# Attention, a gated MLP and a spatial gating MLP in one program: w_out rounded by casting transfers of GpSimd, and the first chunk re-sequenced

**Profiler page.** The page is one execution under the profiler, slowest core; times in us unless marked ns, Lnnn a source line. Parts: engine busy times, 40 slices in busy tenths (PEclk is TensorE's granted clock), DMA queues, the critical chain, the costliest instruction groups (busy, mean ns, idle before and its releaser), DMA issues.

```text
span 500.3 us, 9375 instructions
## 1 busy us (share of the span) xinstructions
PE 483.5 (97%) x3801; PEld 434.5 (87%) x3801; DVE 271.2 (54%) x481; ACT 250.2 (50%) x657; POOL 88.1 (18%) x152
## 2 busy tenths in 40 slices
PE   7898699999999999999999999999999999999997
PEld 5698599888888888888899989989998999989996
DVE  3679954797549865596369544833054503450130
ACT  3889653876438743784078374244213521261212
POOL 2672112231223223132012110000000100010000
PEclk9999799999999999999999999999999999999999
DMA  8951053013310322002300600001000110002002
GB/s 324 392 191 44 27 184 108 0 43 106 108 43 0 106 59 71 0 13 76 144 2 1 203 0 1 1 0 72 25 1 2 46 50 1 1 0 96 1 0 96
DMA packets 13439, 33.03 MB, mean 66 GB/s; under 512 B 1362, under 2 KB 1362, under 8 KB 13396
## 3 DMA queue, kind: packets, MB, share of 16 engines
q1 hardware_dynamic: 13396, 32.43, 18.5%
HBM read 27.71 MB, written 4.72 MB: 65 GB/s over the span
## 4 chain that ended last, share of the span: by engine, by line
PE 84%; ACT 6%; DVE 6%; issue 2%; POOL 1%; POOLq 0%; ACTq 0%; DVEq 0%
PE dense L440 44%; PE pt_ps L440 9%; PE score L440 9%; PE pt_ps L664 6%; PE score L664 6%; PE dense L512 4%; PE pt_ps L489 3%; PE score L475 3%; ACT vp L717 2%; DVE tmp L973 1%; POOL ident L1299 1%; PE score L462 1%; DVE prob_t L944 1%; DVE negmax L916 1%; DVE qk L1102 1%
## 5 line engine op out<-in xcount | busy, mean ns | idle before, releaser
L440 PE MATMUL dense<-ar,wr 128*128 128x512 f32 (+2 forms) x456 | 99.9, 374 | 2.6 <-DVE wr L950 2.6
L440 PE MATMUL dense<-xr,wr 128*128 128x512 f32 (+2 forms) x480 | 101.4, 371 | 0.2 <-DVE xr L935 0.2
L440 PEld LDWEIGHTS dense<-xr,wr 128*128 128x128 f32 x480 | 87.8, 188 | 12.8 <-DVE xr L935 0.4
L440 PEld LDWEIGHTS dense<-ar,wr 128*128 128x128 f32 x456 | 82.4, 188 | 14.2 <-DVE wr L950 3.1
L973 DVE SCALAR_TENSOR_TENSOR tmp<-tmp,taps 128x512 f32<-128x512 f32 (+2 forms) x80 | 57.3, 718 | 22.9 <-ACT tmp L767 21.4
L440 PE MATMUL dense<-wr,xr 128*128 128x512 f32 x216 | 49.7, 390 | 0.0
L717 ACT ACTIVATE vp<-score,bias 128x128 f32<-128x128 f32 x128 | 44.9, 381 | 9.5 <-DVE bias L920 9.3
L1223 POOL TENSOR_TENSOR vp<-vp,recip 128x1024 f32<-128x1024 f32 x16 | 30.7, 1918 | 98.1 <-DVE recip L929 98.1
L440 PEld LDWEIGHTS dense<-wr,xr 128*128 128x128 f32 x216 | 40.4, 188 | 8.2
L759 ACT ACTIVATE tmp<-dense 128x512 f32<-128x512 f32 (+2 forms) x40 | 21.9, 548 | 32.5 <-PE dense L440 32.5
L1299 POOL TENSOR_TENSOR ident<-ident,minus_half 128x1 f32<-128x1 f32 x18 | 9.9, 548 | 151.6 <-DVE ident L1092 151.6
(11 more groups left out here) (114 smaller groups left out, 712.1 us busy)
## 6 DMA issues: line engine op xcount, KB each, us to landing
vp<-v_rows SPq DMA_DIRECT2D x32, 256.0 KB, 4.0
qk<-qk_steps SPq DMA_DIRECT2D x10, 768.0 KB, 4.4
out_t<-vp SPq DMA_DIRECT2D x16, 288.0 KB, 2.1
x2keep<-w_in SPq DMA_DIRECT2D x2, 1024.0 KB, 9.8
qk<-w_in SPq DMA_DIRECT2D x1, 2048.0 KB, 9.5
qk<-qk_steps SPq DMA_DIRECT2D x3, 512.0 KB, 4.9
x2keep<-w_out SPq DMA_DIRECT2D x1, 1280.0 KB, 13.4
vp<-w_spatial_t SPq DMA_DIRECT2D x1, 1152.0 KB
```

The source lines that it names most:

```text
L440: last = mm(dst, stationary(a, t), moving(c, t), start=(t == 0 and n == 0), stop=(t == of - 1 and n == 2))
```

**Starting point.**

| what | value |
|---|---|
| median time | 501.73 us |
| profiled execution: time, span | 502.16 us, 500.3 us |
| busy share: PE, VectorE, ScalarE, GpSimd | 97%, 54%, 50%, 18% |
| granted clock of TensorE over 50 to 60 us, 60 to 70 us (elsewhere 1.00) | 0.85, 0.81 |
| first product with w_in starts, second chunk's first product starts | 26.52 us, 84.02 us |
| last two up tiles done, fifth exponentials (n = 4) on ScalarE | 44.39 us, 28.70 to 31.45 us |
| ScalarE's loads of a function table in the first chunk | 33.80 us and 53.53 us, 1.28 us each |
| exponentials n = 5, first to last | 54.82 to 57.57 us |

**Task.**

```python
# 1. attention, causal window of 64 keys: B=4, H=8, S=576, D=64
scores = where(mask, scale * q @ k.T, -1e9)
attn   = softmax(scores) @ v                 # -> x, (4, 576, 512)
# 2. MLP with a 3-tap convolution along the sequence, d_ff = 1024
h      = relu(x @ w_in)
x2     = (h * sigmoid(conv3(h))) @ w_out     # (4, 576, 512)
# 3. MLP with a spatial gate
u, v   = split(relu(x2 @ w_in2))
out    = (u * (w_spatial @ layernorm(v) + b_spatial)) @ w_out2
```

**Change tried.** ScalarE no longer makes the high part of w_out: GpSimd issues two transfers that read w_out from memory and write it in type fp32r (tiles 0 to 4 after `normalise(2)`, tiles 5 to 7 after `normalise(4)`). VectorE makes the high part of the first half of w_in (four pieces) and the low part of w_out in another order; scores, maximum and exponentials of step 4 are moved forward; a one-column sigmoid stands before `up` on ScalarE; and the first portion of the first chunk gets twelve pieces, two of them ahead of the transposes.

```diff
-        SHARES = [[6, 8, 9, 9], [13, 6, 5, 8], [13, 6, 5, 8], [13, 11, 8]]
+        SHARES = [[12, 8, 6, 6], [13, 6, 5, 8], [13, 6, 5, 8], [13, 11, 8]]
 ...
# TensorE
             transposes(2)
-            warm(4, dense[:, 0, :])
+            scores(4)
             values(2)
-            scores(4)
 ...
-                    early = 0 if n + 2 < DOUBLES or n + 1 == DOUBLES else share // 2
+                    early = 2 if n == RAMP + 1 else 0 if n + 2 < DOUBLES or n + 1 == DOUBLES else share // 2
 ...
# ScalarE
-            def split_out(t):
-                act.wait_ge(out_loaded[0 if t < OUT_A else 1], 16)
-                nc.scalar.activation(wout[0][:, t, :], raw_out(t), ACT.Copy).then_inc(split_hi_out, 1)
 ...
-                    if c == 0 and 3 <= f < 7:
-                        split_out(f - 3)
             exponentials(2)
             x_high(0)
-            for i in range(4):
-                split_in(i)
+            exponentials(3)
             x_high(1)
-            exponentials(3)
-            x_high(2)
             for i in range(4, 8):
                 split_in(i)
+            x_high(2)
             exponentials(4)
+            act.wait_ge(consts, 1)
+            nc.scalar.activation(table_hint, minus_half[:, :], ACT.Sigmoid)
 ...
-                    if n == RAMP:
-                        for t in range(4, FT):
-                            split_out(t)
 ...
# VectorE
+            def split_in(i):
+                dve.wait_ge(in_loaded[i // KT], 16)
+                vec.tensor_scalar(in_piece(win[0], i), in_piece(raw_in, i), 1.0, None, ALU.mult
+                                  ).then_inc(split_hi_in, 1)
             def out_low(t):
-                dve.wait_ge(split_hi_out, t + 1)
+                dve.wait_ge(out_loaded[0 if t < OUT_A else 1], 16)
+                dve.wait_ge(out_hi_loaded[0 if t < OUT_A else 1], 16)
 ...
-                    if c == 0 and f in (6, 7):
-                        out_low(f - 6)
+                    if c == 0 and 5 <= f < 8:
+                        out_low(f - 5)
 ...
             copy_transposed(1)
+            for i in range(KT):
+                split_in(i)
+            reciprocals(3)
             copy_transposed(2)
             x_low(1)
-            reciprocals(3)
+            softmax_maximum(4)
             x_low(2)
-            softmax_maximum(4)
+            reciprocals(4)
             copy_transposed(3)
-            reciprocals(4)
 ...
+                    if n == RAMP:
+                        out_low(3)
                     x_low(n)
 ...
                     if n == RAMP:
-                        out_low(2)
-                        out_low(3)
+                        out_low(4)
 ...
# GpSimd
             normalise(1)
             normalise(2)
+            pl.dma_start(wout[0][:, 0:OUT_A, :], w_out_t[:, 0:OUT_A, :]).then_inc(out_hi_loaded[0], 16)
             for i in range(4):
                 in_low(i)
 ...
             normalise(4)
+            pl.dma_start(wout[0][:, OUT_A:FT, :], w_out_t[:, OUT_A:FT, :]).then_inc(out_hi_loaded[1], 16)
```

More of the change, by code:

```diff
@@ L165, in program @@
         minus_half = sb("minus_half", [P, 1], F32)
+        table_hint = sb("table_hint", [P, 1], F32)[:, :]
         dense = pb("dense", [P, 4, 512])
@@ L191, in program @@
         split_hi_in = sem("split_hi_in")
-        split_hi_out = sem("split_hi_out")
+        split_hi_late = sem("split_hi_late")
+        out_hi_loaded = [sem(f"out_hi_loaded{i}") for i in range(2)]
         split_lo_in = sem("split_lo_in")
@@ L733, in split_in @@
                 act.wait_ge(in_loaded[i // KT], 16)
-                nc.scalar.activation(in_piece(win[0], i), in_piece(raw_in, i), ACT.Copy).then_inc(split_hi_in, 1)
-            def split_out(t):
-                act.wait_ge(out_loaded[0 if t < OUT_A else 1], 16)
-                nc.scalar.activation(wout[0][:, t, :], raw_out(t), ACT.Copy).then_inc(split_hi_out, 1)
+                nc.scalar.activation(in_piece(win[0], i), in_piece(raw_in, i), ACT.Copy).then_inc(split_hi_late, 1)
             def gate_high(c, f):
@@ L1047, in _ @@
                     if n == RAMP:
-                        for t in range(4, FT):
+                        for t in range(5, FT):
                             out_low(t)
@@ L1226, in in_low @@
             def in_low(i):
-                pool.wait_ge(split_hi_in, i + 1)
+                if i < KT:
+                    pool.wait_ge(split_hi_in, i + 1)
+                else:
+                    pool.wait_ge(split_hi_late, i - KT + 1)
                 pl.tensor_tensor(in_piece(win[1], i), in_piece(raw_in, i), in_piece(win[0], i).bitcast(F32),
@@ L1262, in carries @@
                 save_carry(c, FT - 1)
+            w_out_t = w_out.rearrange("(t p) n -> p t n", p=P)
             normalise(1)
             normalise(2)
+            pl.dma_start(wout[0][:, 0:OUT_A, :], w_out_t[:, 0:OUT_A, :]).then_inc(out_hi_loaded[0], 16)
             for i in range(4):
```

**Forecast.** TensorE bounds the kernel (97% busy). Waits of 6.4 us plus about 2.8 us of lower clock allow at most about 9.2 us; with about 0.3 us lost at the start, a gain of about 8 us: 494.0 us, range 492.2 to 497.5.

**Outcome.** Run time stayed within half a per cent, up by 0.26%.

The changed kernel takes 502.62 us (median of 20 runs, 502.02 to 503.76) against 501.32 us for the kernel before beside it: a ratio of 1.0026, 95% interval 1.0020 to 1.0032. It is a quarter of a per cent slower, where 494 us was forecast. The two profiled executions lie closer than the medians (502.31 us with a span of 500.5 us, against 502.16 and 500.3).

The account below looks back on a forecast made before the run.

Parts of the forecast that it names:

- three waits of TensorE: Around the first portion of the product with w_out: 1.66, 0.89 and 3.84 us, forecast to shrink to under 1 us.
- 2.8 us lost at a lower clock: Behind the last wait, clock 0.81 to 0.85: scores, values and transposes lose about 2.8 us; the clock should stay up.
- slip of about 0.3 us at the start: GpSimd's low parts of w_in slip behind a transfer's issue; the product with w_in, at 26.52 us, may slip 0.3 us.
- the risk on the slower side: Issuing casting transfers holds GpSimd many microseconds, product with w_in about 10 us late, clock falls: about 504 us; chance 0.05.
- 3.3 us that later portions no longer carry: Six more pieces in the first portion, 18 matmuls of about 0.18 us, give TensorE work and relieve later portions.
- maximum of step 5: On VectorE in the first chunk: reached near 49 instead of 52.02 us, so exponentials 5 end near 54, not 57.6.
- 4.00 us of the first four taps: Stretch in the chain behind the waits where four taps took 4.00 us; the table load was to leave it.

**Why the prediction was wrong.**

The prediction was 494.0 us, 8 us faster. It had found three waits of TensorE around the first portion of the product with w_out, 6.4 us, and 2.8 us lost at a lower clock behind them, and expected nearly all of it back for a slip of about 0.3 us at the start. The kernel became 0.26% slower: 502.62 us against 501.32.

**The main cause of the outcome: the start slipped by 5.55 us, not 0.3.** The step that failed is this price of the start. It counted only GpSimd's issue of a transfer, and left out the four roundings of w_in that the change gives to VectorE, and what they meet there. In the changed kernel the third of them takes 3.32 us instead of 0.42, because VectorE is kept out while GpSimd subtracts to make the low parts of w_in, and an addition on eight elements behind it takes 1.22 us. The transposed copy that TensorE waits for comes 2.8 us late. The other 0.9 us of the later start come from the maximum of step 4 and its scaling (1.24 us beside GpSimd), which the new order puts ahead of the last input of the product. TensorE stands idle, its granted clock falls to 0.50, and the 84 matmuls behind the first tile of the product with w_in start at 35.07 instead of 29.52 us (3.71 us later start, 1.84 us for twelve matmuls at the lower clock).

That GpSimd beside VectorE is the cause was shown by one added wait: with GpSimd starting its low parts only after all four roundings, the roundings take 1.72 us together, the product with w_in starts at 27.52 us at full clock, and the kernel takes 499.62 instead of 502.62 us. With the whole order ahead of the product put back and the rest of the change kept it takes 499.34 us. The change also drops four extra matmuls (`warm`) ahead of the product; the kernel with the added wait has none either, and its clock stays at 1.00.

**It is not the casting transfers.** The prediction saw the risk on the slower side in their issue holding GpSimd for many microseconds. The issue took 1.25 us, and without the transfers the start stayed late and the time was 504.35 us.

**It is not the roundings as such.** With them back on ScalarE the kernel still took 502.91 us: now an addition on eight elements waited 2.93 us behind GpSimd in the same place, ahead of the same copy. In both kernels GpSimd keeps out an operation of VectorE that stands ahead of the copy, whichever it is.

This agrees in kind with the Trainium skill, page "SBUF — State Buffer", section "Who interferes with whom": VectorE and GpSimd share a pair of ports, held exclusively, and the loser is fully blocked. The page says that the holder keeps the pair for the whole instruction; in these traces VectorE sometimes waited over several instructions, 2.93 us against instructions of about 1.24 us issued back to back, and the measurement decides.

**Behind the start the gain was 5.2 us, not 8, mainly because two new waits opened.** From the 84 matmuls to the second chunk the changed kernel needs 49.33 us, before 54.50. The three waits and the lower clock went nearly as forecast. But TensorE now waits 1.20 us for the exponentials of step 6 and 1.14 us for the copy of the first output tile, 2.34 us that the kernel before did not have; both stand, at 1.20 to 1.89 and 1.13 to 1.15 us, in every variant with this sharing of pieces. Where they come from is read from the rows and the kernel; no run tests it.
- The 1.20 us follow the second portion, which has eight pieces in both kernels (the two pieces that the change puts ahead of the transposes stand in this portion, and not in the first, as the description of the change has it). So no piece had been taken from there. Before, TensorE needed 10.22 us from the scores of step 6 to those of step 7, about 2.8 us of them lost to the lower clock. The exponentials of step 6 end 8.6 us after these scores begin (9.2 before), and TensorE at full clock is there first. So part of the 2.8 us that were counted for the clock could not be won.
- The 1.14 us stand ahead of the 25th of the 32 pieces, which needs the copy of the first output tile. With six pieces moved into the first portion this piece falls into the third portion and no longer into the fourth, while VectorE still makes the copy behind the exponentials of step 7. The six pieces were counted as 3.3 us that later portions no longer carry, without the wait that opens there.

**A repaired start alone would not have brought the 8 us.** In the kernel with the added wait the same stretch takes 51.05 us, a gain of 3.45. The maximum of step 5 on VectorE, forecast near 49 us, came there at 52.54, after 52.02 before. The prediction read the 4.00 us of the first four taps as the cost of a table load beside them. In the kernel before, one of the four takes 2.16 us, beside GpSimd's scaling of the probabilities of step 4, and the others about 0.62:

```profile
32.80 2.16 DVE L973 SCALAR_TENSOR_TENSOR tmp<-tmp,taps 128x384 f32<-128x384 f32 x1 [0.23 <-ACT tmp L767]
...
32.65 1.90 POOL L1223 TENSOR_TENSOR vp<-vp,recip 128x1024 f32<-128x1024 f32 x1 [0.34 <-DVE recip L929]
```

So moving the exponentials and the table load forward was not enough: with the added wait the first two taps took 1.51 and 2.13 us beside GpSimd. They took 0.62 each when GpSimd's second four subtractions were replaced by shorter memsets, so that it was done earlier, and the maximum then came at 50.73 us. In the changed kernel itself the maximum came at 55.40, but 20.33 us behind the start of the 84 matmuls, where it was 22.50 before: because the start was late, GpSimd was already done and no tap was held up.

**What was right:** the three waits fell from 6.4 to 1.36 us, where under 1 us was forecast, and the clock stayed up behind them.

What stays open: the profiled executions differ by 0.15 us and the second chunk's start by 0.38 us, while the medians differ by 1.3 us. The profiled execution of the kernel before (502.16 us) lies near the top of its twenty others (500.89 to 502.27), that of the changed kernel (502.31) in the lower half of its own (502.02 to 503.76). The mean granted clock differs between executions of the changed kernel: at 0.993 the span is 500.2 to 500.9 us, at 0.988 or 0.989 it is 501.3 to 502.0. Why it differs, no run shows.

**What to carry to other kernels.**

Before giving VectorE work in a stretch where GpSimd runs back to back on on-chip data, look in the trace for operations far over their usual time (eight elements in 1.2 us, one of four equal roundings in 3.3) and keep such operations out of the chain that TensorE waits for, or hold GpSimd back until they are done. A row that merges four operations hides which of them waited: narrow the stretch before naming a cause. And when a wait closes or the clock comes back, TensorE reaches the next engine's result sooner, and pieces moved forward meet what they need before it is ready: price the waits that open there.

**What the runs showed of the hardware.**

- VectorE's wait behind GpSimd strikes the smallest operation too: an addition on 128x8 elements took 0.16 us free, 1.22 and 2.93 us beside GpSimd's subtractions, and 0.68 us beside its memsets, ending with the last of them. Copies out of PSUM (1.18 to 1.23 us) and the reductions from PSUM (1.22 us) did not stretch.
- The wait can outlast one operation of GpSimd: a rounding took 3.32 us over two subtractions of 1.25 us and the end of a transfer's issue, the addition 2.93 us until the last of four subtractions had ended.
- GpSimd is held up as well: its scaling of 128x1024 probabilities took 1.90 us, but 2.21 us beside VectorE's taps and 2.23 us beside its low parts of w_out.
- A casting transfer of 1,280 KB cost GpSimd 1.25 us to issue and landed 14.1 us later; one of 768 KB cost 0.82 and landed in 5.0 us. No row of VectorE or TensorE shows a wait for them.
